# Loading the first attention operands in three parts on two queues, with zero products on TensorE meanwhile

## What was changed

The first pair's keys and queries come in three transfers each, for blocks 0 and 1, 2 and 3, 4 and 5; the keys are issued by SyncE, the queries by ScalarE. A new SBUF tile of zeros (128 x 512, float32r) is filled by VectorE as its first instruction. TensorE waits for it, multiplies it 6 times by itself into PSUM bank 5 in front of the wait for the first part, and 3 times in front of the wait for the second. Nothing reads what these products write.

```diff
--- before.py
+++ after.py
@@ -147,7 +147,8 @@
 
     BODY = BATCH * NB
     ALL_STEPS = HEAD_PAIRS * BODY
-    FIRST = 2 * P
+    FIRST_KEYS = [(0 if i == 0 else KEY_START[2 * i - 1] + WIDTH[2 * i - 1], KEY_START[2 * i + 1] + WIDTH[2 * i + 1])
+                  for i in range(3)]
 
     T_LAG, D_LAG, S_LAG, V_LAG, X_LAG = 2, 2, 4, 4, 6
     assert BODY % PROBS_RING == 0 and BODY % 4 == 0 and NB % 2 == 0
@@ -205,6 +206,7 @@
         raw = [attn(f"raw{b}", [P, QK], F32) for b in range(2)]
         values = [attn(f"values{b}", [P, NB, P], F32) for b in range(2)]
         sink_values = [attn(f"sink_values{b}", [P, 2, P], F32) for b in range(2)]
+        zeros = attn("zeros", [P, BANK], F32R)
         masks = attn("masks", [P, len(MASK_AT), WMAX], F32)
         identity = place("identity", [P, P], F32, at_identity)
         probs = attn("probs", [P, PROBS_RING, WMAX, 2], F32)
@@ -243,8 +245,9 @@
             at = (ring(k) * WMAX + 2 * P) * 2
             return probs[:, :, :, :].rearrange("p r w h -> p (r w h)")[:, at:at + 4 * SINKS]
 
-        first_loaded = [sem(f"first_loaded{i}") for i in range(2)]
-        rest_loaded = [sem(f"rest_loaded{i}") for i in range(2)]
+        keys_loaded = [sem(f"keys_loaded{i}") for i in range(3)]
+        queries_loaded = [sem(f"queries_loaded{i}") for i in range(3)]
+        zeros_ready = sem("zeros_ready")
         raw_loaded = [sem(f"raw_loaded{b}") for b in range(2)]
         v_loaded = [sem(f"v_loaded{b}") for b in range(2)]
         up_loaded = [sem(f"up_loaded{i}") for i in range(2)]
@@ -445,10 +448,8 @@
                     sp.dma_start(out[c * CHUNK + t * P:c * CHUNK + (t + 1) * P, :], y_stage[:, t, :]
                                  ).then_inc(y_stored[t % 2], 16)
 
-            for i, at in enumerate((0, KC)):
-                sp.dma_start(raw[0][:, at:at + FIRST], qk[0, 0, :, at:at + FIRST]).then_inc(first_loaded[i], 16)
-            for i, (at, end) in enumerate(((FIRST, KC), (KC + FIRST, QK))):
-                sp.dma_start(raw[0][:, at:end], qk[0, 0, :, at:end]).then_inc(rest_loaded[i], 16)
+            for i, (at, end) in enumerate(FIRST_KEYS):
+                sp.dma_start(raw[0][:, at:end], qk[0, 0, :, at:end]).then_inc(keys_loaded[i], 16)
             load_body(0)
             for p in range(2):
                 load_up(0, p)
@@ -582,6 +583,10 @@
 
         @block.scalar
         def _(act):
+            for i in range(3):
+                at, end = KC + 2 * i * P, KC + 2 * (i + 1) * P
+                act.dma_start(raw[0][:, at:end], qk[0, 0, :, at:end]).then_inc(queries_loaded[i], 16)
+
             def exps(it, k, h):
                 act.wait_ge(masked, 2 * steps(it, k) + h + 1)
                 tile = probs[:, ring(k), 0:WIDTH[BLOCK(k)], h]
@@ -728,6 +733,7 @@
 
         @block.vector
         def _(dve):
+            dve.memset(zeros[:, :].bitcast(F32), 0.0).then_inc(zeros_ready, 1)
             dve.memset(sides_at(0, P), 0.0).then_inc(sides_cleared, 1)
             dve.memset(one_half[:, :], 0.5).then_inc(half_ready, 1)
             def mask(h, it, k):
@@ -932,15 +938,19 @@
 
         @block.tensor
         def _(pe):
+            def keep_warm(count):
+                for _ in range(count):
+                    pe.matmul(psum[:, 5, :], zeros[:, 0:P], zeros[:, :], start=True, stop=True)
+
+            pe.wait_ge(zeros_ready, 1)
+
             def scores(it, k):
                 b, i = PAIR(k), BLOCK(k)
                 if isinstance(it, int) and it == 0 and k < NB:
-                    if i == 0:
-                        pe.wait_ge(first_loaded[0], 16)
-                        pe.wait_ge(first_loaded[1], 16)
-                    elif i == 2:
-                        pe.wait_ge(rest_loaded[0], 16)
-                        pe.wait_ge(rest_loaded[1], 16)
+                    if i % 2 == 0:
+                        keep_warm((6, 3, 0)[i // 2])
+                        pe.wait_ge(keys_loaded[i // 2], 16)
+                        pe.wait_ge(queries_loaded[i // 2], 16)
                 elif i == 0:
                     pe.wait_ge(raw_loaded[b], 16 * (it + b))
                 free = 2 * (steps(it, k) - 1)
```

## What the kernel has to compute

```python
def _attn_ref(q, k, v, n_sink, window):
    scores = scale * np.matmul(q, k.transpose(0, 1, 3, 2))
    keep = is_sink | in_window
    scores = np.where(keep, scores, -1000000000.0)
    scores = scores - np.max(scores, axis=-1, keepdims=True)
    a = np.exp(scores)
    a = a / (np.sum(a, axis=-1, keepdims=True) + 1e-09)
    return np.matmul(a, v)
...
x = attn_out.transpose(0, 2, 1, 3).reshape(1536, 512)
x = moe(x)     # h = x @ w_in (512 x 2048); g = h * clip(h + 3, 0, 6) / 6;      g @ w_out
x = moe2(x)    # the same sizes;            g = h / (1 + exp(-1.702 h));        g @ w_out
```

## Where the time went without the edit

| what | value |
|---|---|
| time, median of 3 runs | 607.16 us (606.81 to 607.42) |
| profiled execution: time, span | 607.62 us, 605.8 us |
| TensorE busy, share of the span | 595.0 us, 98% |
| VectorE, ScalarE, GpSimd busy | 410.4, 273.0, 168.3 us |
| TensorE waiting for the first pair's transfers | 4.6 us, 2 waits |
| granted TensorE clock, 0 to 96 us | 1.00 in every stretch asked for |

### Its profile

How to read it: one execution, slowest core, us unless ns; L and a number is a source line. 1 busy time by engine, 2 the same in 40 slices (tenths; PEclk the granted TensorE clock), 3 DMA queues, 4 the chain that set the end, 5 groups by cost and what they waited for, 6 DMA issues and landing times.

```text
span 605.8 us, 11129 instructions
## 1 busy us (share of the span) xinstructions
PE 595.0 (98%) x4080; PEld 528.6 (87%) x4080; DVE 410.4 (68%) x812; ACT 273.0 (45%) x587; POOL 168.3 (28%) x180
## 2 busy tenths in 40 slices
PE   6999999999999999999999999999999999999997
PEld 4878779888898999989898999989898999989896
DVE  4778996679997354665546987799755457554543
ACT  5778774546464232442324755456323225222322
POOL 3145341888920000000000797894000000000000
PEclk9999999999999999999999999999999999999999
DMA  5725282577885445453634558778647445465501
GB/s 191 273 90 175 88 304 70 189 256 262 306 344 196 170 155 209 137 228 121 221 142 156 190 207 299 261 266 319 219 153 248 186 150 216 134 217 203 211 31 70
DMA packets 16280, 119.09 MB, mean 197 GB/s; under 512 B 1904, under 2 KB 2288, under 8 KB 10096
## 3 DMA queue, kind: packets, MB, share of 16 engines
q1 hardware_dynamic: 16240, 118.60, 54.4%
HBM read 86.08 MB, written 32.51 MB: 196 GB/s over the span
## 4 chain that ended last, share of the span: by engine, by line
PE 88%; DVE 5%; issue 3%; ACT 2%; POOL 1%; DMA 1%; SPq 0%; DVEq 0%; ACTq 0%
PE psum L1020 12%; PE psum L1022 12%; PE psum L1021 12%; PE psum L1062 7%; PE psum L1063 7%; PE psum L1064 7%; PE psum L1058 6%; PE psum L1057 6%; PE psum L1059 6%; PE psum L950 4%; PE psum L990 3%; PE psum L961 3%; DVE gated L896 1%; PE psum L995 1%; POOL up_split L541 1%
## 5 line engine op out<-in xcount | busy, mean ns | idle before, releaser
L1020 PE MATMUL psum<-x_split,up_split 128*128 128x256 f32 x672 | 190.9, 284 | 0.5 <-POOL up_split L541 0.4
L1022 PE MATMUL psum<-x_split,up_split 128*128 128x256 f32 x672 | 190.1, 283 | 0.0
L1021 PE MATMUL psum<-x_split,up_split 128*128 128x256 f32 x672 | 190.1, 283 | 0.0
L1020 PEld LDWEIGHTS psum<-x_split,up_split 128*128 128x128 f32 x672 | 128.7, 192 | 4.9 <-POOL up_split L541 2.8
L1021 PEld LDWEIGHTS psum<-x_split,up_split 128*128 128x128 f32 x672 | 128.8, 192 | 1.6
L1022 PEld LDWEIGHTS psum<-x_split,up_split 128*128 128x128 f32 x672 | 128.8, 192 | 0.0
L541 POOL TENSOR_TENSOR up_split<-up_raw,up_split 128x512 fp32r<-128x512 f32 (+1 forms) x32 | 38.6, 1225 | 190.2 <-ACT up_split L628 190.2
L878 DVE TENSOR_TENSOR hidden<-psum,hidden 128x512 f32<-128x512 f32 x48 | 33.0, 687 | 77.7 <-PE psum L1022 77.7
L690 ACT ACTIVATE gated<-hidden,one_half 128x512 f32<-128x512 f32 x48 | 32.4, 716 | 100.3 <-DVE hidden L889 100.3
L1057 PE MATMUL psum<-gated_split,down_split 128*128 128x512 f32 x192 | 75.0, 391 | 0.0
L1062 PE MATMUL psum<-down_split,gated_split 128*128 128x512 f32 x192 | 75.0, 391 | 0.0
(11 more groups left out here) (77 smaller groups left out, 899.7 us busy)
## 6 DMA issues: line engine op xcount, KB each, us to landing
up_split<-kept_up SPq DMA_DIRECT2D x32, 1792.0 KB, 7.3
kept_up<-up_split SPq DMA_DIRECT2D x16, 1792.0 KB, 6.6
up_raw<-w SPq DMA_DIRECT2D x16, 512.0 KB, 8.5
down_raw<-w SPq DMA_DIRECT2D x16, 512.0 KB, 9.3
raw<-qk SPq DMA_DIRECT2D x7, 900.0 KB, 4.6
values<-v_keys SPq DMA_DIRECT2D x8, 384.0 KB
out<-y_stage SPq DMA_DIRECT2D x12, 256.0 KB, 8.5
raw<-qk SPq DMA_DIRECT2D x1, 388.0 KB, 3.9
```

What stands on the lines that cost most here:

```text
L1020: pe.matmul(product_at(q), w_high, x_high, start=d == 0, stop=False)
L1021: pe.matmul(product_at(q), w_high, x_low, start=False, stop=False)
L1022: last = pe.matmul(product_at(q), w_low, x_high, start=False, stop=d == 1)
```

## Measured

The edit hardly moved the run time (-0.18%).

| | kernel before | this |
|---|---|---|
| median | 606.84 us (20 runs, 605.98 to 607.58) | 605.81 us (20 runs, 605.05 to 606.57) |
| ratio, 95% interval | | 0.9982, 0.9975 to 0.9989 |
| profiled execution: time, span | 607.62 us, 605.8 us | 605.78 us, 604.0 us |
| TensorE waiting for the first pair's transfers | 4.6 us, 2 waits | none over 0.2 us |

The account below looks back on a forecast made before the run. The load until 6.18 us, then TensorE, was taken as the bound; 2.8 us from earlier fast work less 0.4 and 0.7 us gave a 1.7 us gain, so 605.4 us, between 604.3 and 606.7 us.

Parts of the forecast that it names:

- a sum of 1.7 us: Start of the kernel: 2.8 us from faster early TensorE pieces, less 0.4 us and 0.7 us of costs.
- the zeros bring the fast rate to the second group of scores: Behind the second load: TensorE, on zeros from about 1.5 us, reaches its fast rate by the first real work there.
- three slow pieces lose 2.8 us: Early TensorE: two pieces of eight score passes and six transposes lose 1.03, 0.77 and 0.96 us, 2.8 us together.
- the six zeros take 2.6 to 3 us and end later than the first part lands: Before the first scores: six slow zero products end near 4.3 us, later than the 3.84 us when scores began.
- three more zeros cost 0.6 to 1.5 us and eat the earlier second part of the load: Before the second group: three zeros cost 0.6 to 1.5 us, eating the second part's landing near 5 instead of 6.2 us.
- VectorE's masks give back 0.7 us: Once TensorE is fast, scores two steps ahead wait 0.42 us each for VectorE's mask, giving back about 0.7 us.
- the gain reaches the end: Behind the start-up stretch attention is bound by TensorE, so the 1.7 us gain should reach the kernel's end.
- The strongest way to the other side: ScalarE's queries land a microsecond late, zeros delay both score groups, no earlier fast rate: 608.5 us; slower by over 0.2%: 0.05.
- Faster by over 0.2%: Whole kernel: the outcome that its time falls by more than 0.2%, given chance 0.64.
- within 0.2%: Whole kernel: the outcome that its time changes by no more than 0.2%, given chance 0.31.

## Afterwards

### Why the prediction was right in direction and too large in size

The main cause of the outcome: TensorE works at half its rate at the start of the kernel, and the change puts zeros into that time instead of attention's first work; behind the zeros three pieces of real work (the second group of scores, the transposes, the third group of scores) took 3.14 us instead of 5.64 us in the traces, and the first of them started 0.58 us later. The zeros alone do it: with the transfers of the kernel before left as they were, the kernel took 605.58 us beside 606.88. The median fell from 606.84 to 605.81 us, by 1.03 us (0.7 to 1.5 by the interval). Forecast were 605.4 us, between 604.3 and 606.7, and a sum of 1.7 us.

- That the zeros bring the fast rate to the second group of scores held: eight score passes took 1.08 us instead of 2.11.
- The size of the term "three slow pieces lose 2.8 us" was the step that failed. Against the trace that it was read from the sum nearly came out: the pieces would have lost 2.76 us and lost 2.50, and with the later start the lead behind them was 1.92 us, where the forecast had 1.7. But that trace is of one execution, in which the rate rose late: it took 607.62 us, longer than all 20 timed ones, whose median is 606.84. A second trace of the unchanged kernel had the third piece at 1.15 us instead of 2.04, a span of 604.6 us instead of 605.8, and so had already 1.2 us of the gain by chance. Against that trace the change's span of 604.0 us is 0.6 us better, against the first 1.8; the medians lie between, at 1.03.
- Luck brought the forecast time nearer than the sum: 605.4 us is the sum taken from 607.16 us, the median of three executions, and the median of twenty was 0.32 us lower. The sum is 0.7 us too large, the time 0.4 us too low.
- That the six zeros take 2.6 to 3 us and end later than the first part lands held: 2.92 us, to 4.39 us instead of scores from 3.84 us. The sum had 0.4 us for the delay, and the second group of scores started 0.58 us later.
- That three more zeros cost 0.6 to 1.5 us and eat the earlier second part of the load held in the trace: they took 0.90 us, and with the transfers of the kernel before in place of the new ones the lines of the chain were the same to 0.02 us. Taking the three away gave 604.98 us, and 605.42 us in a second measurement. With five zeros in front of the first scores and none later it was 605.11 us. Over all 19 executions of these two kernels the mean is 605.28 us, over 32 of the change 605.79, on several chips: in time the three cost 0.51 us (standard error 0.11), a little less than was forecast.
- That VectorE's masks give back 0.7 us was too much for the change. The transposes and the third group took 0.92 and 1.14 us, where they take 0.72 and 1.08 us later in attention: 0.26 us at most. The wait for the masks did appear with the three later zeros taken away, in the trace in which the first group was fast: 0.43 us in front of the second group, and 1.36 us instead of 1.08 for its passes, 0.71 us together.
- That the gain reaches the end nearly held. From the first product with the values to the end of the span there are 592.3 to 592.4 us in the kernels without zeros and 592.5 to 592.7 us in all that have them; 0.1 to 0.4 us of the lead go on the way, with four waits for a copy by VectorE instead of three up to 90 us. Why the zeros bring that fourth wait wasn't found.
- Not foreseen was that the transfers alone, without any zeros, are worth as much as the whole change: 605.73 us beside 606.88. The second group of scores then follows the first without a wait, all of it at the slow rate. The two parts draw on the same 2 us: the one fills the wait for the second load with zeros, the other removes it.
- Faster by over 0.2% had the chance 0.64, and the ratio 0.9982 is short of that bound. With the spread of the rise seen, the chance of within 0.2% should have been the larger.

The strongest way to the other side, ScalarE's transfers late behind its table load, didn't come: ScalarE issued all three from 0.74 to 2.12 us, and loaded the table behind them, from 2.15 to 3.43 us. TensorE waited for neither of the first two parts. In a second trace of the changed kernel it waited 0.76 us in front of the third group of scores, most likely for the last packets of the third part.

### What to carry to other kernels

Products that nothing reads, made while the first load is under way, pay here as long as they end about when the load lands: five or six zero products gave 605.0 to 605.4 us, three more behind the first group of scores gave 0.5 us back, and twelve in front gave back all of it (607.03 us beside 606.74). Split the load and see what it brings alone before adding such work, since both fill the same hole: the split without the zeros gave 605.73 us beside 606.88. Read the same kernel's trace twice before a term of the sum is taken from a start-up stretch, and use a second queue for what it takes off the first: with all six transfers on SyncE and five zeros TensorE waited 0.97 us for the sinks' values, and no gain clear of the noise was left (606.35 us beside 606.82, ratio 0.9987 to 1.0005 by the interval).

### What the runs showed of the hardware that was not expected

- The rate of TensorE rose at different places in executions of the same instructions: before or behind the third group of scores in the kernel before (1.15 or 2.04 us for eight passes), and in the first group or behind it after six zeros (the first group took 0.97, 1.23 and 1.63 us in three traces with the same zeros and transfers in front, and began at 4.32 us in each). The granted clock in the rows stayed 1.00, the level of 2.4 GHz, through slow and fast work.
- What TensorE did before the rise went with when it came: with five zeros or more from 1.46 us on and scores behind them it came between 4.4 and 7.7 us, with scores from 3.4 to 3.9 us and no zeros between 9 and 12.5 us, and with four zeros, a wait of 0.28 us and then scores at about 9.1 us, in one trace.
- Single packets of a queue whose transfers were issued by 2.1 us came as late as 8.5 to 9.0 us, in one trace, while the other queue carried a load of 900 KB.
